# Two adding transfers a chunk in front of TensorE, and six tokens of VectorE's last tap on GpSimd

**Trace summary.** The page is one execution under the profiler, slowest core; times in us unless marked ns, Lnnn a source line. Parts: engine busy times, 40 slices in busy tenths (PEclk is TensorE's granted clock), DMA queues, the critical chain, the costliest instruction groups (busy, mean ns, idle before and its releaser), DMA issues.

```text
span 524.1 us, 12531 instructions
## 1 busy us (share of the span) xinstructions
PE 509.3 (97%) x4064; PEld 472.5 (90%) x4064; DVE 407.0 (78%) x829; ACT 277.6 (53%) x612; POOL 222.2 (42%) x215
## 2 busy tenths in 40 slices
PE   6899999999999999999999999999999999999995
PEld 5799998899999658999999999999999999999995
DVE  6999999999998474877667777677776777767764
ACT  2244444444454353666556665556655566555662
POOL 5997888888874030522111521112511122111220
PEclk9999999999999999999999999999999999999999
DMA  8556667766320676140100341000330000100002
GB/s 266 182 186 184 199 223 227 222 207 203 123 106 2 215 227 183 37 136 39 53 30 30 89 117 55 30 30 31 110 121 30 30 31 32 60 30 30 31 30 68
DMA packets 36107, 55.49 MB, mean 106 GB/s; under 512 B 3180, under 2 KB 28972, under 8 KB 34408
## 3 DMA queue, kind: packets, MB, share of 16 engines
q1 hardware_dynamic: 35952, 54.76, 32.6%
q10 hardware_dynamic: 120, 0.28, 0.2%
HBM read 36.68 MB, written 11.01 MB: 91 GB/s over the span
## 4 chain that ended last, share of the span: by engine, by line
PE 89%; DVE 4%; ACT 2%; issue 1%; DMA 1%; POOL 0%; ACTq 0%; SPq 0%; DVEq 0%; POOLq 0%
PE bank L1036 33%; PE bank L785 20%; PE bank L1038 15%; PE bank L1008 11%; PE bank L816 3%; PE bank L827 3%; PE bank L853 2%; ACT xcT L597 1%; DMA w1e<-in_moe_w 1%; DVE prod L1174 1%; DVE logit L1252 1%; DVE rmx L1248 1%; PE bank L1050 1%; PE bank L841 1%; PE bank L843 1%
## 5 line engine op out<-in xcount | busy, mean ns | idle before, releaser
L1036 PE MATMUL bank<-w2s,h_hi 128*128 128x384 f32 x896 | 266.1, 353 | 0.0
L1038 PE MATMUL bank<-w2s,h_lo 128*128 128x192 f32 x896 | 224.2, 250 | 0.0
L1479 DVE SCALAR_TENSOR_TENSOR h_lo<-bank,h_hi 128x512 fp32r<-128x512 f32 x224 | 154.8, 691 | 73.5 <-ACT h_hi L738 60.7
L738 ACT ACTIVATE h_hi<-bank 128x512 fp32r<-128x512 f32 x224 | 135.0, 603 | 118.1 <-PE bank L1008 118.0
L1038 PEld LDWEIGHTS bank<-w2s,h_lo 128*128 128x128 f32 x896 | 170.4, 190 | 9.2
L1036 PEld LDWEIGHTS bank<-w2s,h_hi 128*128 128x128 f32 x896 | 168.9, 188 | 0.0
L528 POOL TENSOR_TENSOR y_all<-y_even 128x192 f32<-128x192 f32 x55 | 32.9, 598 | 228.4 <-ACT y_even L732 228.4
L785 PE MATMUL bank<-ident,prod 128*128 128x128 f32 x1020 | 119.5, 273 | 2.1 <-DVE prod L1174 2.1
L1174 DVE TENSOR_TENSOR prod<-x_raw,bank 128x1536 f32<-128x1536 f32 x70 | 119.8, 1744 | 0.1
L785 PEld LDWEIGHTS bank<-ident,prod 128*128 128x128 f32 x1020 | 111.9, 141 | 8.5 <-issue 4.5
L1008 PE MATMUL bank<-cT,gs 128*128 (+1 forms) x224 | 92.9, 415 | 0.1
(11 more groups left out here) (144 smaller groups left out, 382.1 us busy)
## 6 DMA issues: line engine op xcount, KB each, us to landing
x_raw<-in_x SPq DMA_DIRECT2D x13, 1344.0 KB, 6.1
out<-y_all SPq DMA_DIRECT2D x27, 384.0 KB, 2.4
sw<-in_moe_w SPq DMA_DIRECT2D x8, 768.0 KB, 8.7
cT<-eT_hi SPq DMA_DIRECT2D x32, 112.0 KB, 2.3
cT<-eT_lo SPq DMA_DIRECT2D x32, 112.0 KB, 2.3
w_raw<-in_weight_gen SPq DMA_DIRECT2D x14, 224.0 KB, 8.2
sw2b<-in_moe_w SPq DMA_DIRECT2D x1, 3072.0 KB, 15.9
sw2a<-in_moe_w SPq DMA_DIRECT2D x2, 768.0 KB, 8.3
```

What stands on the lines that cost most here:

```text
L738: nc.scalar.activation(h_hi[:, fc % 4, :], p_h[fc % 2][:, :], ACT.Relu).then_inc(hi_sb, 1)
L1036: nc.tensor.matmul(y_bank(par, s)[:, 0:2 * D], h_hi[:, fc % 4, s * P:(s + 1) * P], w2s[:, fc, :], start=(fc == 0), stop=False)
L1038: mm = nc.tensor.matmul(y_bank(par, s)[:, D:2 * D], h_lo[:, fc % 4, s * P:(s + 1) * P], w2s[:, fc, 0:D], start=False, stop=(fc == FC - 1))
L1479: nc.vector.scalar_tensor_tensor(h_lo[:, fc % 4, :], p_h[fc % 2][:, :], 0.0, h_hi[:, fc % 4, :].bitcast(F32), ALU.max, ALU.subtract).then_ ...
```

**Old kernel.**

- Median of three runs: 526.11 us
- The profiled execution, its time and its span: 525.92 us, 524.1 us
- Granted TensorE clock, mean of the span: 0.999
- TensorE busy in the span: 509.3 us (97%)
- VectorE busy in the span: 407.0 us (78%)
- GpSimd busy in the span: 222.2 us (42%)
- Busy from 105 to 120 us: TensorE, VectorE, GpSimd: 15.00, 14.83, 13.10 of 15 us
- DMA share and rate from 105 to 120 us: 0.68, 196 GB/s

**Computes.**

```python
w = weight_gen - np.max(weight_gen, axis=-1, keepdims=True)
w = np.exp(w)
w = w / (np.sum(w, axis=-1, keepdims=True) + 1e-09)
pad = K - 1                                   # K = 7 taps, H = 8 heads of 24 channels
x_pad = np.concatenate([np.zeros((B, pad, D)), x], axis=1)
idx = np.arange(S)[:, None] + np.arange(K)[None, :]
x_unf = x_pad[:, idx, :].reshape(B, S, K, H, group)
out = np.einsum('bshk,bskhg->bshg', w, x_unf) # B, S, D = 4, 3584, 192
# second layer, on x = out as (14336, 192):
logits = x @ phi                              # softmax over tokens, then slot sums d.T @ x
# ... 8 experts on 32 slots, mixed back; third layer: gate, one expert a token
```

**Change tried.** GpSimd's first product gets VectorE's product of tap 0 added by a DMA transfer that GpSimd issues, and then GpSimd's second product by a second transfer (each 128 x 1536 float32, in SBUF). GpSimd's own addition goes. TensorE no longer sends tap 0 as a term, save in the last chunk, where no transfers are made. In the last tap of VectorE GpSimd makes six of the eight tokens (`part_product`), after it has issued the second transfer; VectorE makes the other two. GpSimd's loop over chunks is written out.

```diff
 HALO = K - 1
 JD, JW, JM = J * D, J * H * K, J * M
 KV = 5
+PT = 6
+XP = PT * D // P
 KS = K + 1
 XB = JD // P
 E2 = 2
...
         r0 = (top[0] + 31) // 32 * 32
         x_raw, o = at("x_raw", r0, [P, 2, (J + HALO) * D])
         w_raw, o = at("w_raw", o, [P, 2, JW])
-        w_pool, o = at("w_pool", o, [P, 2, J * H, K - KV])
+        w_pool, o = at("w_pool", o, [P, 2, J * H, K - KV + 1])
         dT, o = at("dT", o, [P, 2, P])
         dx, o = at("dx", o, [P, JM])
         cT, o2 = at("cT", r0, [P, 2 * BQ, NT], F32R)
...
                 sp.dma_start(w_raw[:, par, :], w_d[:, bass.ds(c * JW, JW)]).then_inc(w_in[par], 16)
                 wait_for(sp, last_tap, c - 1)
                 wait_for(sp, pool_last, c - 1)
+                wait_for(sp, part_tap, c - 1)
                 if isinstance(c, int) and c == 0:
                     sp.dma_start(x_raw[:, 0, HALO * D:], x_d[:, 0:J * D]).then_inc(x_in[0], 16)
                     sp.wait_ge(halo_set, 1)
...
             for c in range(4 + E, C):
                 load(c, c % 2)
 
-            sp.wait_ge(term, KV * (C - 1) + K - 1)
+            sp.wait_ge(term, (KV - 1) * (C - 1) + K - 1)
             sp.wait_ge(x_ps, NB * C)
             sp.dma_start(sw2b[:, 0:E // 2 - E2], sw2_d[:, E2:E // 2]).then_inc(sw2b_in[0], 16)
             sp.dma_start(sw2b[:, E // 2 - E2:], sw2_d[:, E // 2:]).then_inc(sw2b_in[1], 16)
...
                 nc.gpsimd.tensor_tensor(v, v, rw[:, :].unsqueeze(2).broadcast_to([P, J * H, K]),
                                         ALU.subtract).then_inc(w_sub, 1)
 
+            def heads(v):
+                return v.rearrange("p (a g) -> p a g", g=G)
+
             def pool_product(c, par, k, dst):
                 if k == KV:
                     pool.wait_ge(x_in[par], 8 * (c - par) + 16)
-                    if isinstance(c, int) and c == 0:
+                    if c == 0:
                         pool.wait_ge(halo_in, 2 * nb * 16)
                     pool.wait_ge(w_two, c + 1)
                     wait_for(pool, x_ps, NB * (c - 1))
                 else:
-                    wait_for(pool, pool_add, c)
+                    wait_for(pool, pool_add, 16 * c)
                 t = K - 1 - k
-                xs = x_raw[:, par, t * D:t * D + JD].rearrange("p (a g) -> p a g", g=G)
+                xs = heads(x_raw[:, par, t * D:t * D + JD])
                 ws = w_pool[:, par, :, t:t + 1].broadcast_to([P, J * H, G])
-                nc.gpsimd.tensor_tensor(prod[:, dst, :].rearrange("p (a g) -> p a g", g=G), xs, ws, ALU.mult).then_inc(pool_tap if k == KV else pool_last, 1)
+                nc.gpsimd.tensor_tensor(heads(prod[:, dst, :]), xs, ws, ALU.mult).then_inc(pool_tap if k == KV else pool_last, 1)
+
+            def part_product(c, par):
+                t = K - KV
+                wait_for(pool, term, (KV - 1) * c)
+                xs = heads(x_raw[:, par, t * D:(t + PT) * D])
+                ws = w_pool[:, par, 0:PT * H, t:t + 1].broadcast_to([P, PT * H, G])
+                nc.gpsimd.tensor_tensor(heads(prod[:, KV - 1, 0:PT * D]), xs, ws, ALU.mult).then_inc(part_tap, 1)
 
             def sums(c, par, last):
                 pool_product(c, par, KV, KV + par)
                 if not last:
+                    pool.wait_ge(pool_tap, c + 1)
+                    pool.wait_ge(tap, (KV - 1) * c + 1)
+                    nc.gpsimd.dma_start(prod[:, KV + par, :], prod[:, 0, :], accum_op=ALU.add).then_inc(first_add, 16)
                     w_shift(c + 1, 1 - par)
                 pool_product(c, par, KV + 1, KV + 2)
-                if last:
-                    return
-                pool.wait_ge(pool_tap, c + 1)
-                pool.wait_ge(pool_last, c + 1)
-                nc.gpsimd.tensor_tensor(prod[:, KV + par, :], prod[:, KV + par, :], prod[:, KV + 2, :], ALU.add).then_inc(pool_add, 1)
-
-            sums(0, 0, False)
-            sums(1, 1, False)
-            with pool.Fori(2, C - 3, 2) as c:
-                sums(c, 0, False)
-                sums(c + 1, 1, False)
-            sums(C - 2, 0, False)
-            sums(C - 1, 1, True)
+                if not last:
+                    pool.wait_ge(first_add, 16 * (c + 1))
+                    pool.wait_ge(pool_last, c + 1)
+                    nc.gpsimd.dma_start(prod[:, KV + par, :], prod[:, KV + 2, :], accum_op=ALU.add).then_inc(pool_add, 16)
+                part_product(c, par)
+
+            for c in range(C):
+                sums(c, c % 2, c == C - 1)
 
             def cut(q, n):
 
...
 
         @block.tensor
         def _(pe):
-            def add_term(c, src, first, last):
-                for n in range(XB):
+            def add_term(c, src, first, last, lo=0):
+                for n in range(lo, XB):
                     if first and n % 4 == 0:
                         wait_for(pe, xT_sb, NB * (c - 1) + n // 4 + 1)
                     mm = nc.tensor.matmul(p_conv[n // 4][:, n % 4 * P:(n % 4 + 1) * P], prod[:, src, n * P:(n + 1) * P],
...
                     pe.wait_ge(tap, (KV - 1) * c + k + 1)
                 else:
                     pe.wait_ge(last_tap, c + 1)
-                add_term(c, k, k == 0, k == KV - 1 and final(c))
+                    pe.wait_ge(part_tap, c + 1)
+                add_term(c, k, k == (0 if final(c) else 1), k == KV - 1 and final(c))
 
             def pool_term(c, par):
-                pe.wait_ge(pool_add, c + 1)
+                pe.wait_ge(pool_add, 16 * (c + 1))
                 add_term(c, KV + par, False, True)
 
             def pool_products(c, par):
...
                 if live(c - 1):
                     logits(c - 1)
                 if live(c):
-                    tap_term(c, 0)
+                    if final(c):
+                        tap_term(c, 0)
                     tap_term(c, 1)
                 if live(c - 1):
                     back(c - 1, 0)
...
 
             def w_norms(c, par):
                 dve.wait_ge(w_rec, c + 1)
-                wait_for(dve, pool_last, c - 1)
+                wait_for(dve, part_tap, c - 1)
                 e = taps(w_exp[:, par, :], KS)
 
                 def first_taps():
-                    nc.vector.tensor_tensor(w_pool[:, par], e[:, :, 0:K - KV], p_wr.unsqueeze(2).broadcast_to([P, J * H, K - KV]),
-                                            ALU.mult).then_inc(w_two, 1)
+                    nc.vector.tensor_tensor(w_pool[:, par], e[:, :, 0:K - KV + 1],
+                                            p_wr.unsqueeze(2).broadcast_to([P, J * H, K - KV + 1]), ALU.mult).then_inc(w_two, 1)
 
                 start = isinstance(c, int) and c == 0
                 if not start:
...
                     dve.wait_ge(w_norm, c + 1)
                 elif k == 1 and isinstance(c, int) and c == 0:
                     dve.wait_ge(halo_in, 2 * nb * 16)
-                wait_for(dve, term, KV * (c - 1) + k + 1)
+                if k == 0:
+                    wait_for(dve, first_add, 16 * c)
+                else:
+                    wait_for(dve, term, (KV - 1) * (c - 1) + k)
                 t = K - 1 - k
-                xs = x_raw[:, par, t * D:t * D + JD].rearrange("p (a g) -> p a g", g=G)
-                ws = p_w5[:, :, t - (K - KV):t - (K - KV) + 1].broadcast_to([P, J * H, G])
-                nc.vector.tensor_tensor(prod[:, k, :].rearrange("p (a g) -> p a g", g=G), xs, ws, ALU.mult).then_inc(tap if k < KV - 1 else last_tap, 1)
+                j = PT if k == KV - 1 else 0
+                xs = x_raw[:, par, (t + j) * D:t * D + JD].rearrange("p (a g) -> p a g", g=G)
+                ws = p_w5[:, j * H:, t - (K - KV):t - (K - KV) + 1].broadcast_to([P, (J - j) * H, G])
+                nc.vector.tensor_tensor(prod[:, k, j * D:].rearrange("p (a g) -> p a g", g=G), xs, ws, ALU.mult).then_inc(tap if k < KV - 1 else last_tap, 1)
 
             def chunk_max(c):
 
```

More of the change, by code:

```diff
@@ L218, in mixed_experts @@
         tap, last_tap = sem("tap"), sem("last_tap")
-        pool_tap, pool_last, pool_add = sem("pool_tap"), sem("pool_last"), sem("pool_add")
+        pool_tap, pool_last, pool_add, first_add = sem("pool_tap"), sem("pool_last"), sem("pool_add"), sem("first_add")
+        part_tap = sem("part_tap")
         term = sem("term")
```

**After the run.** Slower: a run takes 14.0% more time than it did.

The kernel after takes 599.14 us (median of four runs, 597.45 to 601.55) against 526.1 us before: 1.1398 times the time, 95% interval 1.1363 to 1.1433. It is slower by 73 us.

What follows compares the result with a forecast made beforehand. TensorE bound the chunk before (11.60 us); after, GpSimd's wait for the adding transfer would: 6 + L with L = 6.5, 12.5 us a chunk, 0.9 x 13 = 12 us lost. Forecast 537 us, range 512 to 560, chance of slower 0.58.

Steps and rivals of the forecast that it cites:

- TensorE as the bound before: Loop over chunks: TensorE's 72 transposes and the rest follow each other, 11.60 us a chunk; VectorE is as full.
- 1.31 us of transposes: The change takes 12 transposes off TensorE in 13 of 14 chunks, 1.31 us each chunk, and about 1.3 us off VectorE.
- L: Time an adding transfer of 768 KB takes to land; taken as 6.5 us, from plain transfers' 4.9 and 8.7 us.
- a chunk of 6 + L us: GpSimd's round: 2.83 + L + 2.12 us and about 1 us of issuing, as it waits for the first transfer.
- second path: TensorE's step and VectorE's next maximum wait on the second transfer: 2.83 + 2L, 1.3, some 8 us over two chunks.
- its own case of 8.7 us and 40 us lost: With L = 8.7, the landing where the queue was full, a chunk takes 14.7 us, a loss of 40 us.
- busy for two thirds of the loop: Loads of x and expert weights already keep the transfer engines busy this long, the reason given for L = 6.5.
- 10.3 us: What TensorE and VectorE would both come down to a chunk once the change takes their work off.
- The way to the other side: Adding transfers land in under 4.5 us, TensorE's 10.3 us set the chunk: about 510 us; chance of faster 0.35.

**Why the prediction was wrong.**

**The cause.** The kernel became slower because two additions in flight a chunk, 768 KB each, fill the 16 DMA engines beside the loads of the loop, and because GpSimd stands and waits for the first of them. A chunk went from 11.6 to 17.8 us, and the loop from 148.1 to 218.7 us, 70.6 of the 73 us. Two steps, each of them measured, take it back. With the transfers kept but nothing waiting for them (and two of ten weight loads moved behind the loop) a chunk took 14.8 us, with the DMA engines busy all of the time: 3.0 us were all the waits for the transfers together. With the transfers copying instead of adding on top of that, it took 11.4 us, about as before: 3.4 us were what adding costs over copying. In the other order the shares shift a little: copies with all waits kept took 15.1 us, so 2.7 us for the adding and 3.7 for the waits. A copy took 1.9 to 2.0 us of the 16 engines and an addition 3.9 to 4.0.

**The direction, and the bound that it rested on.** The prediction had TensorE as the bound before, 11.60 us a chunk, and 1.31 us of transposes and as much of VectorE's work taken off. That was right: VectorE's busy time fell by 15 us, and TensorE made 864 of these transposes in place of 1020. It had the time of the transfers, L, decide, with a chunk of 6 + L us because GpSimd waits in order. That was right as a form: a chunk that took 18.72 us had a first transfer of 12.22, which leaves 6.5 for the rest. Over the whole loop a chunk took 218.7 / 13 = 16.8 us where 12.5 were forecast; less the 6.5, the first transfer's mean is 10.3 us. The prediction's second path, two transfers in series for every two chunks, was not the bound: up to 224.92 us every transfer among the products in the chain is a first one, and the second took about 6 us. Slower was the right direction, for a reason that was in part the right one, the waiting; the other part, the engines' own time, the prediction did not have.

**The step that failed is the size of L.** It was put at 6.5 us, between 4.9 and 8.7 us, the landing of one plain transfer of the same size and the median of eight others in the trace of before, and the loss at 12 us, with 560 us as the upper end; its own case of 8.7 us and 40 us lost would have been 566 us, beyond that end. (526 + 12 is 538 and not the 537 stated, which changes nothing.) The first transfer took 11 to 12 us in most chunks. Three things were left out:

- *Adding is not copying.* The landings of plain loads were taken for those of additions. In quiet places of the runs the shortest landing of an addition was 5.6 us and that of a copy of the same bytes 3.5 us; with copies in place of the additions and all waits kept, the first transfer took 9.0 us and the kernel 565.67 us.
- *The moment of issue.* The 8.7 us was taken as the worst case of a full queue. But the end of GpSimd's part of the last tap sets off the next loads, 2.4 MB, and one product of GpSimd later the next transfer (loads from 93.86 us on and the transfer at 96.74 us, in one chunk), so that the first transfer meets all of these loads in ten of the 13 chunks. A transfer of a sixteenth of the size, issued at the same place, still took 6.7 us to land, where 2.2 us was its shortest, and that kernel still took 548.53 us. With the weight loads out of the loop the full first transfer took 8.6 us.
- *The sum of the DMA engines' time.* The prediction saw them busy for two thirds of the loop and let this lengthen L a little. It never added up: the 54.76 MB of the queue that has the loads take 28.4% of 596.9 us in the run after, 3.1 us a MB, so 7.4 us for the 2.39 MB of a chunk with a weight load; two additions at 4.0 us bring this to 15.4 us, which is above 11.6 whatever waits for what. It agrees with the DMA share after, 0.88 from 90 to 120 us, since 15.4 of 17.8 us is 0.87. The 14.8 us measured with the waits away, the engines full, lie within 5% of this sum, and with the other eight weight loads taken out of the loop as well it fell to 12.2 us.

With the trace of before alone the last sum could have been estimated for copies: 32.6% of 524.1 us over 54.76 MB is 3.1 us a MB, 7.5 us for the loads and, at the same rate, 2.5 us for each of two transfers of 0.79 MB, 12.4 us in all, more than the 11.6 us of the chunk. It is an estimate and no bound: the copies measured later took 1.9 to 2.0 us each, which makes 11.3 to 11.5 us. Either figure says, without any number on adding, that the DMA engines would have next to no time to spare in a chunk of 11.6 us, and that 10.3 us could not be had.

**The way to the other side** was put at 510 us, if TensorE's 10.3 us set the chunk. It was not to be had in this form. Even with copies that nothing waited for, the chunk was 11.4 us. GpSimd, relieved of its addition, had been given three quarters of a product and two issues, and when it waits for nothing its own round with adding transfers took 154.96 - 143.74 = 11.2 us in the run where the additions were free of waits.

**What stays open.** No run moved GpSimd's part of the last tap ahead of its wait with all else kept, so how much of the 3.0 us a better order alone would give back was not tried. Nor was it measured by itself how the 11 us of the first transfer divide into its own work and its place behind the loads; the copy (9.0), the small transfer (6.7) and the run without weight loads (8.6) bound it. The granted TensorE clock fell with its idling: 0.86 from 90 to 130 us after, between the levels 1.2 and 2.4 GHz, following an idle time of 6.7 us; before, it was 1.00 throughout the loop. TensorE is not in the chain there, so this cost is off the path in that chunk; that it costs nothing in the whole run was not shown.

The Trainium skill's page "DMA: Bandwidth & Descriptors", section "Anatomy of one DMA — SWDGE (gpsimd) path", gives 2.0 us plus bytes / 436e3 for one transfer issued by GpSimd. For 786,432 bytes that is an estimate of 3.8 us; the shortest copy here landed in 3.5 us, close to it, and the shortest addition, in 5.6 us, does not follow it. The same page of the Trainium skill, section "SWDGE vs HWDGE vs iDMA", says that the queues fed by GpSimd and by the other engines are distinct and that a DMA engine goes round between them. What the small transfer shows, 6.7 us beside the loads and 2.2 us at its shortest, fits a sharing of the engines; the turns themselves no run here shows.

**What to carry to other kernels.**

Before work is moved to the DMA engines, add up their time per round as for any other engine: the bytes that they move already, at the rate that the queue's share of the span gives, and the new ones, and compare this with the round. (For transfers within SBUF that rate is an estimate alone: it gave 2.5 us where a copy took 1.9 and an addition 3.9.) Price an adding transfer at twice a copy of the same bytes (3.9 against 1.9 us of the 16 engines for 768 KB here), and look at what is in the queue at the moment when it will be issued rather than at a median landing. An engine that waits in order for a transfer passes every microsecond of its landing, beyond the work that is placed between the issue and the wait, on to all that follows in its queue.

**What the runs showed of the hardware.**

- An addition in flight from SBUF to SBUF costs the DMA engines twice the time of a copy, 3.9 to 4.0 us of the 16 engines against 1.9 to 2.0 for 768 KB: with the engines full, the loop moved 265 GB/s with additions and 341 GB/s with copies.
- A transfer's landing can have little to do with its size: 48 KB took 6.7 us where 2.4 MB of loads were ahead of it, and 2.2 us where it landed fastest.
- GpSimd's issue of an addition shows as 0.88 us and that of a copy as 0.59 us in the trace, and its product of 1536 columns as 3.15 us after additions and 2.87 us after copies. Part of this may be the record, since the next instruction is shown as starting before the end of the one before it.
